# TensorE's middle part of an attention stage as an engine loop over pairs of batches, with q turned head by head by ordinary products

**Profile.** The page is one execution under the profiler, slowest core; times in us unless marked ns, Lnnn a source line. Parts: engine busy times, 40 slices in busy tenths (PEclk is TensorE's granted clock), DMA queues, the critical chain, the costliest instruction groups (busy, mean ns, idle before and its releaser), DMA issues.

```text
span 1464.1 us, 25176 instructions
## 1 busy us (share of the span) xinstructions
PE 1377.7 (94%) x8290; PEld 1133.1 (77%) x8291; DVE 905.3 (62%) x1525; ACT 444.3 (30%) x768; POOL 297.8 (20%) x354
## 2 busy tenths in 40 slices
PE   4677789999999999999999999999999999999997
PEld 4566678878888888777788888888888888888886
DVE  3667876777577775466765556555665556655551
ACT  3665222223222223244422124222232222321231
POOL 0054445444444443222010001100001000010011
PEclk9978799999999999999999999999999999999999
DMA  9993366767567766389975441744408444044420
GB/s 347 335 331 121 105 175 192 230 193 216 160 182 212 206 178 173 122 273 337 340 192 184 148 149 49 210 178 151 154 27 234 153 150 165 14 180 151 151 80 29
DMA packets 132434, 262.69 MB, mean 179 GB/s; under 512 B 20200, under 2 KB 85736, under 8 KB 126208
## 3 DMA queue, kind: packets, MB, share of 16 engines
q1 hardware_dynamic: 72928, 200.20, 41.0%
q10 hardware_dynamic: 48224, 31.71, 8.4%
q0 software_dynamic: 11200, 29.69, 6.2%
HBM read 179.44 MB, written 51.73 MB: 158 GB/s over the span
## 4 chain that ended last, share of the span: by engine, by line
PE 76%; DVE 7%; issue 6%; DMA 5%; ACT 2%; DVEq 2%; ACTq 1%; SPq 0%; another core or an unknown queue 0%; POOL 0%; POOLq 0%
PE ps L1715 31%; PE ps L1695 17%; PE ps L1557 10%; PE ps L1543 10%; PE ps L1685 2%; PE ps L1574 1%; PE ps L1523 1%; DMA mixes<-mix 1%; DMA vt<-in_v 1%; PE ps L1599 1%; DVE ew L1042 1%; DVEq L1307 1%; DMA wraw<-in_moe_w_out 1%; PE ps L1727 1%; DVE ht L1223 1%
## 5 line engine op out<-in xcount | busy, mean ns | idle before, releaser
L1715 PE MATMUL ps<-a_hi,st 128*128 128x512 f32 x1344 | 421.5, 389 | 0.7 <-DVE u L1460 0.5
L1715 PEld LDWEIGHTS ps<-a_hi,st 128*128 128x128 f32 x1344 | 252.4, 188 | 53.9 <-DVE a_lo L1418 0.9
L1695 PE MATMUL ps<-wo,shi 128*128 128x512 f32 x816 | 255.6, 395 | 6.4 <-DVE slo L1427 5.6
L1715 PE MATMUL ps<-a_lo,st 128*128 128x512 f32 x672 | 261.4, 389 | 0.0
L1543 PE MATMUL ps<-ew,xhi 128*128 (+1 forms) x640 | 202.8, 399 | 5.0 <-DVE xlo L1148 5.0
L1557 PE MATMUL ps<-ew,hhi 128*128 (+1 forms) x640 | 200.8, 396 | 5.4 <-DVE hlo L1230 5.3
L1695 PEld LDWEIGHTS ps<-wo,shi 128*128 128x128 f32 x816 | 154.3, 190 | 43.1 <-DVE slo L1427 5.4
L740 POOL DMA_INDIRECT out<-ot,out_tok x36 | 35.9, 998 | 722.1 <-ACT ot L910 716.9
L1695 PE MATMUL ps<-wo,slo 128*128 128x512 f32 x408 | 161.5, 396 | 0.0
L1543 PEld LDWEIGHTS ps<-ew,xhi 128*128 128x128 f32 x640 | 122.9, 193 | 31.7 <-issue 6.3
L1557 PEld LDWEIGHTS ps<-ew,hhi 128*128 128x128 f32 x640 | 121.9, 191 | 32.5 <-issue 7.1
(11 more groups left out here) (242 smaller groups left out, 1829.8 us busy)
## 6 DMA issues: line engine op xcount, KB each, us to landing
st<-mixes SPq DMA_DIRECT2D x48, 1792.0 KB
raw<-in_moe_w SPq DMA_DIRECT2D x64, 512.0 KB
hq<-h ACTq DMA_DIRECT2D x160, 128.0 KB
mixes<-mix SPq DMA_DIRECT2D x24, 512.0 KB, 8.4
xg<-xs ACTq DMA_DIRECT2D x146, 64.0 KB
kt<-in_k SPq DMA_DIRECT2D x8, 1152.0 KB, 9.8
vt<-in_v SPq DMA_DIRECT2D x8, 1152.0 KB, 12.8
qt<-in_q SPq DMA_DIRECT2D x8, 1152.0 KB, 8.6
```

The source lines that it names most:

```text
L1695: last = mm(ps[:, 4 + m, :], s[:, rows], wo[f // 2][:, w, f % 2], start=(f == 0 and w == 0 and s is shi[slot]), stop=(f == GC - 1 and s is ...
L1715: last = mm(bank_of(f, idx), st[f % 2][:, at:at + 128], x[:, idx, k, :], start=(k == 0 and w == 0 and x is a_hi), stop=(k == 1 and w == 1))
```

**Old kernel.**

| | before |
|---|---|
| time, median of 3 runs | 1460.73 us (1458.27 to 1464.31) |
| span of the profiled execution | 1464.1 us |
| TensorE matmul busy | 1377.7 us (94%) |
| TensorE weight loads busy | 1133.1 us (77%) |
| VectorE busy | 905.3 us (62%) |
| ScalarE busy | 444.3 us (30%) |
| instructions recorded | 25176 |

**Computes.**

```python
# q, k, v: [8, 8, 576, 64] float32 (batch, heads, sequence, head dimension)
kv = einsum('bhsd,bhse->bhde', k, v)
out = einsum('bhsd,bhde->bhse', q, kv)
x = out / sqrt(mean(out * out, -1) + 1e-6) * g_norm     # as [4608, 512]
e = argmax(x @ w_gate + modality_bias[modality_id], 1)  # 8 experts
x = gate_weight * (relu(x @ w1[e]) @ w2[e])             # 512 -> 1024 -> 512
return (sigmoid(x @ wg_gate) * (x @ wg_val)) @ w_out    # 512 -> 1536 -> 512
```

**Patch.** The slots of the attention stage fall into a straight-line start (6 slots), an engine loop of three trips of 9 slots (two batches each), and a straight-line end (10 slots). Within the loop the counts that TensorE waits for are worked out from the loop's register, each group of such waits is followed by an increment of a semaphore `pe_turn`, and the two routing steps that fall into the loop stand under conditions on the trip. The PSUM bank pair of a product is now chosen by its slot within a pair of batches; as that has 9 slots, the first slot of a pair of batches has the banks of the slot before it and waits until that one is wholly normalised. The copy of q on ScalarE and its tile `qp` are gone: TensorE takes each head's 128 x 64 piece of `qt` as the stationary operand of an ordinary float32 product with the identity, eight a slot, where there were four transposes of 128 x 128. The next load of q waits for these products.

```diff
         def outs(o):
 
-            return ps[:, 4 + 2 * (o % 2):6 + 2 * (o % 2), :].rearrange("p b (h c) -> p (b h) c", h=2)[:, :, 0:2 * KX].rearrange("p h (j c) -> p h j c", j=2)
+            slot = o % J % 2
+            return ps[:, 4 + 2 * slot:6 + 2 * slot, :].rearrange("p b (h c) -> p (b h) c", h=2)[:, :, 0:2 * KX].rearrange("p h (j c) -> p h j c", j=2)
...
-                        sp.wait_ge(qp_made, s)
+                        sp.wait_ge(pe_qt, s)
...
-                if s < S:
-                    wait(act, pe_qt, s - 1)
-                    for b in sorted({2 * s // J, (2 * s + 1) // J}):
-                        if 2 * s <= J * b or s == 0:
-                            act.wait_ge(q_in[b % 2], 16 * (b // 2 + 1))
-                    made = qp[:, s % 2].rearrange("p j (h d) -> p j h d", h=PAIRS)
-                    if 2 * s // J == (2 * s + 1) // J:
-                        b, j = 2 * s // J, 2 * s % J
-                        last = nc.scalar.copy(made, qt[:, b % 2, :, DH * j:DH * j + 2 * DH].rearrange("p h (j d) -> p j h d", j=2))
-                    else:
-                        for n in range(2):
-                            b, j = (2 * s + n) // J, (2 * s + n) % J
-                            last = nc.scalar.copy(made[:, n], qt[:, b % 2, :, DH * j:DH * j + DH])
-                    last.then_inc(qp_made, 1)
...
+            def settled(p):
+
+                if not isinstance(p, int):
+                    pe.sem_inc(pe_turn, 1)
+
+            def kv_products(p, b, hp1):
+
                 if hp1 == 0:
-                    wait(pe, m_kept, b)
-                    pe.wait_ge(k_in[b % 2], 16 * (b // 2 + 1))
-                    pe.wait_ge(v_in[b % 2], 16 * (b // 2 + 1))
+                    wait(pe, m_kept, 2 * p + b)
+                    pe.wait_ge(k_in[b % 2], 16 * (p + b // 2 + 1))
+                    pe.wait_ge(v_in[b % 2], 16 * (p + b // 2 + 1))
+                    settled(p)
...
-            for hp1 in range(2):
-                kv_products(0, hp1)
-            for s in range(SLOTS):
-                o = s - LAG_OUT
-                if 0 <= o < S:
-                    pe.wait_ge(m_kept, (2 * o + 1) // J + 1)
-                    wait(pe, x_normed, 2 * (o - 1))
+            def first_of(p, c):
+
+                b = BEGIN.index(c) if c in BEGIN else BATCH
+                return b if not isinstance(p, int) or 2 * p + b < BATCH else BATCH
+
+            def attend(p, c):
+
+                if c >= LAG_OUT:
+                    u = c - LAG_OUT
+                    o = J * p + u
+                    pe.wait_ge(m_kept, 2 * p + (2 * u + 1) // J + 1)
+                    wait(pe, x_normed, 2 * o if u % J == 0 else 2 * (o - 1))
                     pe.wait_ge(qt_kept, o + 1)
+                    settled(p)
                     for jj in range(2):
-                        b = (2 * o + jj) // J
+                        b = (2 * u + jj) // J
                         for hp1 in range(2):
                             for n in range(2):
                                 for hp0 in range(2):
                                     rows = slice(DH * hp0, DH * hp0 + DH)
-                                    last = mm(ps[R * n:R * n + R, 4 + 2 * (o % 2) + hp0, 256 * hp1 + KX * jj:256 * hp1 + KX * jj + KX],
-                                              qT[rows, o % 3, 2 * jj + hp1, R * n:R * n + R], kvx[rows, b % 2, hp1, n, :], start=True, stop=True)
+                                    last = mm(ps[R * n:R * n + R, 4 + 2 * (u % J % 2) + hp0, 256 * hp1 + KX * jj:256 * hp1 + KX * jj + KX],
+                                              qT[rows, u % 3, 2 * jj + hp1, R * n:R * n + R], kvx[rows, b % 2, hp1, n, :], start=True, stop=True)
                     last.then_inc(pe_out, 1)
-                if s in BEGIN[1:]:
-                    kv_products(BEGIN.index(s), 1)
-                if s - 2 in BEGIN:
-                    b = BEGIN.index(s - 2)
+                b = first_of(p, c)
+                if 0 < b < BATCH:
+                    kv_products(p, b, 1)
+                b = first_of(p, c - 2)
+                if b < BATCH:
                     if b == 0:
                         pe.wait_ge(const_made, 5)
-                    pe.wait_ge(kvt_kept, b + 1)
+                    pe.wait_ge(kvt_kept, 2 * p + b + 1)
+                    settled(p)
                     for hp1 in range(2):
                         for n in range(2):
                             for hp0 in range(2):
                                 rows, cols = slice(DH * n, DH * n + DH), slice(DH * hp0, DH * hp0 + DH)
                                 last = mm(ps[cols, n, 384 + E * hp1:384 + E * hp1 + E], kvT[rows, hp1, cols], gwg[rows, 2 * hp1 + hp0, :], start=True, stop=True)
                     last.then_inc(pe_m, 1)
-                o = s - LAG_T
-                if 0 <= o < S:
-                    if o == 0:
+                u = c - LAG_T
+                o = J * p + u
+                if u >= 0 and (not isinstance(p, int) or o < S):
+                    if u == 0 and isinstance(p, int) and p == 0:
                         pe.wait_ge(const_made, 1)
-                    pe.wait_ge(qp_made, o + 1)
+                    for b in sorted({2 * u // J, (2 * u + 1) // J}):
+                        if 2 * u <= J * b:
+                            pe.wait_ge(q_in[b % 2], 16 * (p + b // 2 + 1))
                     wait(pe, qt_kept, o)
                     for jj in range(2):
-                        for hp1 in range(2):
-                            at = 128 * (2 * jj + hp1)
-                            last = nc.tensor.transpose(ps[:, 2, at:at + 128], qp[:, o % 2, jj, 128 * hp1:128 * hp1 + 128], ident[:])
+                        b, j = (2 * u + jj) // J, (2 * u + jj) % J
+                        for hp in range(PAIRS):
+                            at = 128 * (2 * jj + hp // 2)
+                            last = mm(ps[DH * (hp % 2):DH * (hp % 2) + DH, 2, at:at + 128], qt[:, b % 2, hp, DH * j:DH * j + DH], ident[:], start=True, stop=True)
                     last.then_inc(pe_qt, 1)
-                if s + 1 in BEGIN[1:]:
-                    kv_products(BEGIN.index(s + 1), 0)
-                if s - 1 in BEGIN:
-                    b = BEGIN.index(s - 1)
+                b = first_of(p, c + 1)
+                if 0 < b < BATCH:
+                    kv_products(p, b, 0)
+                b = first_of(p, c - 1)
+                if b < BATCH:
                     if b == 0:
                         pe.wait_ge(const_made, 1)
-                    pe.wait_ge(kv_kept, 2 * (b + 1))
+                    pe.wait_ge(kv_kept, 2 * (2 * p + b + 1))
                     for hp1 in range(2):
                         last = nc.tensor.transpose(ps[:, 0, 128 + 128 * hp1:256 + 128 * hp1], kvs[:, hp1].rearrange("p n e -> p (n e)"), ident[:])
                     last.then_inc(pe_kvt, 1)
+
...
+            TURNS = (T // (2 * J)) - 1
+            BEFORE = LAG_OUT + LAG_OUT
+            for hp1 in range(2):
+                kv_products(0, 0, hp1)
+            for c in range(BEFORE):
+                attend(0, c)
+            with pe.Fori(0, TURNS) as p:
+                for c in range(BEFORE, BEFORE + J):
+                    attend(p, c)
+                    for g in range(LAST - 1):
+                        for lag, stage in ((LAG_LG, logits), (LAG_RANK, ranks)):
+                            if (ENDS[g] + lag - BEFORE) % J == c - BEFORE:
+                                with pe.If(p == (ENDS[g] + lag - BEFORE) // J):
+                                    stage(g)
+            for s in range(BEFORE + J * TURNS, SLOTS):
+                o = s - LAG_OUT
+                if o < S:
+                    attend(TURNS, s - J * TURNS)
```

More of the change, by code:

```diff
@@ L162, in moe_program @@
     xb = att("xb", [128, RING, HALF], F32)
-    qp = att("qp", [128, 2, 2, D // 2], F32)
     kvs = att("kvs", [128, 2, 2, DH], F32)
@@ L348, in moe_program @@
         bias_step = sem("bias_step")
-        qp_made = sem("qp_made")
         pe_kv, pe_kvt, pe_m, pe_qt, pe_out = (sem(n) for n in ("pe_kv", "pe_kvt", "pe_m", "pe_qt", "pe_out"))
@@ L368, in moe_program @@
         to_made, seat_in = sem("to_made"), sem("seat_in")
-        turn = sem("turn")
+        turn, pe_turn = sem("turn"), sem("pe_turn")
         gate_in = [sem(f"gate_in{n}") for n in range(2)]
@@ L1511, in _ @@
             mm = nc.tensor.matmul
-            def kv_products(b, hp1):
+            def settled(p):
+                if not isinstance(p, int):
+                    pe.sem_inc(pe_turn, 1)
+            def kv_products(p, b, hp1):
                 if hp1 == 0:
-                    wait(pe, m_kept, b)
-                    pe.wait_ge(k_in[b % 2], 16 * (b // 2 + 1))
-                    pe.wait_ge(v_in[b % 2], 16 * (b // 2 + 1))
+                    wait(pe, m_kept, 2 * p + b)
+                    pe.wait_ge(k_in[b % 2], 16 * (p + b // 2 + 1))
+                    pe.wait_ge(v_in[b % 2], 16 * (p + b // 2 + 1))
+                    settled(p)
```

(36 more changed lines are left out.)

**After the run.** Slower: a run takes 0.82% more time than it did.

| | before | after |
|---|---|---|
| time, median of 4 runs | 1461.2 us (1458.27 to 1464.31) | 1474.95 us (1468.22 to 1477.58) |
| ratio, 95% interval | | 1.0082 (1.0054 to 1.0111), slower |

The kernel became slower by 0.8%, 12 us by the ratio, a small change but clear of the noise. The two profiled executions lie closer together (spans of 1464.1 and 1466.4 us), as the one of before ran long in the expert stage (444 us from the first downward product to the gated unit's first, 439 in after), in code that the change does not touch; so the attention stage is compared by itself. Its last routing products (the 48 with `hot_soon`) started at 135.6 us before and at 144.7 us after.

A forecast was written before the change was run, and what follows sets the result against it. No engine was taken to be full in the attention stage; TensorE's order of work set the pace. Gains of 14 and 6 us less losses of 9 and 5 gave 6 us gained: 1455 us, between 1439 and 1474.

The forecast's parts named there:

- the loop: Attention stage: code arrives once, so the second and third trips, 18 of 36 slots, lose their gaps; about 14 us gained.
- ScalarE's copies: Attention stage: 36 copies of some 0.62 us, lying between ScalarE's squares and copies TensorE waits for, go; 6 us credited.
- the products: Turning q in the attention stage: eight products for four transposes add 0.4 us a slot, 15 us, of which 9 count.
- the shared banks: Attention stage: three times a product waits for the whole normalisation of the one before, 1.7 us each, 5 us lost.
- the 33 us of "issue": Attention stage's chain of waits: 18.1% of 185 us where TensorE waits for nothing shown, taken mostly for late straight-line code.
- The gap of 3.22 us: Attention stage: a stretch of "issue" in which TensorE waits for nothing shown, cited beside one of 1.83 us.
- The price of a slot: Turning q: sixteen passes, two side by side, take 1.7 us against 1.3 for four transposes, 0.4 us more.
- The discount from 15 to 9 us: Turning q: only 9 of 15 us count, as transposes lay on the chain for 18 of their 28.8 us.
- The assumption that the loop's body stays loaded: Attention loop: code arrives once and remains for the later trips; the 14 us gain rests on this.

**Why the prediction was wrong.**

The forecast was 1455 us, 6 us faster: 14 us gained by the loop, 6 by ScalarE's copies, 9 lost to the products, 5 to the shared banks. Measured were 1474.95 us against 1461.2, slower by 0.8% (0.5 to 1.1%), 12 us; here and below a difference in us is the excess of the ratio times 1461 us.

The main cause is the wait for the shared PSUM banks. With this wait alone put into the kernel before, it took 1471.92 us, 10.2 us slower. The trace of the changed kernel shows the same: the three products that begin a pair of batches waited 13.9 us for the normalisation of the slot before them, where they and the product behind the last of them had waited 4.9 us before, and the last routing products of the attention stage came 9.1 us later. The rest of the change about cancels: the products cost time in straight-line code, and the loop gives it back. When the four transposes and ScalarE's copies were put back into the changed kernel, it took 1475.05 us, so beside the loop and the banks the products cost nothing that can be seen; when its loop was written out, it took 1484.69 us, so the loop did not make it slow either. The changed kernel with the old banks was not run.

The parts do not add up, and what one costs depends on which others are there. Added in one order, the steps are: products with their later loads and without the copies, 16.4 us slower; the new banks on top, 6.0 us more; the loop on top, 10.4 us back. In the other order: the new banks, 10.2 us slower; the loop on top, 4.6 us more; the products, with the copies gone and the loads later, on top, 2.8 us back. The intervals of these last two steps overlap with those of the kernels that they start from.

Point by point:

- **The loop: 14 us forecast. This is the step that failed.** It read the 33 us of "issue" on the chain as code that arrives late, and let the second and third trip save 14 of them. With q turned as before, loop and banks took 1475.05 us and the banks alone 1471.92: nothing gained. So loop and banks together, forecast to gain 9 us, lost 14.8; the forecast as a whole was off by 18. Between the kernel with the banks alone and the one with loop and banks, about 25 us of waits ahead of the product with kv stand under "issue" in the straight-line code and under VectorE's `xb` in the loop. The gap of 3.22 us that the forecast named was itself such a wait: the `xb` that its product needs ended at 125.36 us, and the product began at 125.46. The other, of 1.83 us, lies inside a block of 72 products without a wait, and was a fetch. In the kernel before, the gaps inside such blocks come to 9.3 us in the whole stage (one of 4.6 us ahead of a block of transposes, in what became the first trip, was probably another fetch), and to 4.7 in the slots that became the second and third trip: this, and not 14 us, is what was there to save. With the products there was more: written out, the changed kernel had 9.3 us of such gaps in these slots, with the loop none, and the loop gained 10.4 us. That the fetches are the whole of these 10.4 us is what the traces suggest; a run that takes the fetches away and leaves the rest was not made.
- **The shared banks: 5 us forecast, 10.2 measured** alone, and about 6 on top of the products. The mechanism was right; the size was taken from the normalisation's own instructions. At the third of the three places VectorE had a routing step to go through first, and TensorE stood for 7.4 us in one piece.
- **The products: 9 us forecast, 17.0 measured** (11.4 to 22.5) in straight-line code with everything else as before, and nothing that can be seen beside the loop and the banks, where the copies went with them. The price of a slot came out right, 0.4 us, by luck: the forecast took 1.3 us for four transposes and 1.7 for the sixteen passes, and at the full clock they take 0.66 and 1.09. The 1.3 us are four times the mean of instructions that overlap; the group's 28.8 us in 36 slots are 0.8 each. The discount from 15 to 9 us, by the transposes' share of the chain, holds in neither kernel. In straight-line code the products also brought more late instructions (gaps inside blocks of products of 21.1 us instead of 9.3). With loop and banks in both kernels, up to 145 us, the products kept TensorE busy for 12.9 us more than the transposes (41.6 instead of 28.7), but the blocks that make kv and those that use it took 9.9 us less (49.5 instead of 59.4), at a mean granted clock of 0.90 instead of 0.73 from 20 to 140 us; the stage ended within 0.3 us of the same time.
- **Later loads: not in the forecast, 5.8 us measured.** With the copy gone, the next load of q can wait only for the turned q. With nothing changed but this wait, the kernel took 1469.09 us (0.4% slower): the third load of q went out at 33.3 instead of 25.4 us, and since the queue of issues is in order, so did the weights, k and v behind it (k at 34.2 instead of 29.4 us).
- **ScalarE's copies: 6 us credited, not shown.** The products with the copies left in and the loads early cost 17.0 us, the later loads 5.8, and the products with neither 16.4. If these added up, leaving the copies out would be worth about 6 us; but parts of this change do not add up, and the interval of the first figure alone reaches more than 5 us to either side.

The assumption that the loop's body stays loaded held: from 80 to 120 us, in the second and third trip, no packet came on the queue that brought seven there before. The Trainium skill ("Runtime: NRT & Kernel Launch", section "Instruction fetch mechanics") says that instructions are refilled in blocks of 16 KiB. The packets of this trace are of that size (0.34 MB in 21). The same section says that "there's no instruction cache that benefits from spatial locality". With three trips through a body of some 1,500 products and weight loads (counted from the code) and no packet on that queue from 80 to 120 us, this case shows a gain that the sentence does not lead one to expect: a body of this size was kept.

**What to carry to other kernels.**

"Issue" in a chain of waits is no proof of late instructions: look for a gap inside a block of products that has no wait in it, and count only those. The gaps ahead of the product with kv here ended with another engine: the product started 0.10 us after the `xb` that it waited for. When parts of a change interact, try each of them from both ends, added to the old kernel and taken out of the new one: the products cost 17.0 us by the first and nothing by the second. Look at what a removed step had released early (here the load of q and all that was queued behind it). Where a loop of an odd number of slots forces double buffers to meet themselves, the wait costs not the latency of the steps between but that of everything the releasing engine has in order before them.

**What the runs showed of the hardware.**

Three things were not expected. Where TensorE stood inside a block of products for its instructions, it went on 1.3 to 1.5 us after the packet on the instruction queue had ended: with the products in straight-line code after a gap of 2.8 us (packet until 97.1 us, products from 98.6), in the kernel before after the gap of 1.83 us (packet until 107.6, products from 108.9). The gap of 2.8 us was followed by a stretch at a granted clock of 0.50, that is 1.2 GHz, which cost nearly another microsecond in the next block. And the later loop of the gated unit, untouched by the change, had more instruction packets (19 from 1000 us on instead of 9), without a cost that can be seen: its products took from 731.5 to 1418.0 us, before from 728.5 to 1415.7.
